# Score matmuls of a gated linear attention as 64x64 tiles of the TensorE array

### What does this kernel compute?

```python
f = 1 / (1 + exp(-f_logit))
for t in range(S):
    state = f[:, :, t, :, None] * state + einsum('bhd,bhe->bhde', k[:, :, t], v[:, :, t])
    y[:, :, t] = einsum('bhd,bhde->bhe', q[:, :, t], state)
x = y.transpose(0, 2, 1, 3).reshape(3072, 384)
p = probs / (probs.sum(-1, keepdims=True) + 1e-9)
out = sum(p[:, e:e+1] * (relu(x @ w1[e]) @ w2[e]) for e in range(4))
result = ((out @ m2w1) * (out @ m2w2)) @ w3 @ w_out
```

### What was edited?

A level below 64 takes 24 matmuls instead of six: for each chunk, two halves of its keys, and for each half the two heads. A matmul has 48 rows (those of its head), 64 columns of weights and 64 moving columns; heads start on partition 0 or 64, and halves of the keys write partitions 0 to 63 or 64 to 127 of PSUM. At size 64 only the first 64 keys are multiplied, 12 matmuls. A PSUM bank holds one head and six chunks instead of two heads and three chunks. The queries take one plane, so VectorE scales 384 columns of queries a level instead of 768 and 768 instead of 1536 at the start of a pair. GpSimd no longer adds the two planes for the product with the states, which reads the one plane. The masked copies keep their size, except that the last level's run on 64 partitions. The load of a pair waits for the outputs of the slot's earlier pair instead of the sum of its planes.

```diff
-        qqk_sb = [sb(f"qqk_sb{i}", [P, 3, S]) for i in range(2)]
+        qk_sb = [sb(f"qk_sb{i}", [P, 2, S]) for i in range(2)]
-        q_boths = [sb(f"q_both{i}", [P, CH - 1, P]) for i in range(2)]
...
         def right_queries(n, size):
-            QQK = slots[slot_of(n)][0]
-            return QQK[0:ROWS, 0:2, :].rearrange("p t (c m two i) -> p t c m two i", c=CH, two=2, i=size)
+            QK = slots[slot_of(n)][0]
+            return QK[0:ROWS, 0, :].rearrange("p (c m two i) -> p c m two i", c=CH, two=2, i=size)[:, :, :, 1, :]
...
-                    w.wait_ge(q_both[before % 2], pair_value(before))
+                    w.wait_ge(y_done[before % 2], pair_value(before, 1, 2))
...
-                elif what == "turn_k":
...
-                    eng.tensor_tensor(flat(q_boths[n % 2])[0:ROWS, :], QQK[0:ROWS, 0, P:S], QQK[0:ROWS, 1, P:S],
-                                      ALU.add).then_inc(q_both[n % 2], 1)
...
-                eng.tensor_tensor(view[:, 0:2, :, 1, :], view[:, 0:2, :, 1, :],
-                                  left.unsqueeze(1).to_broadcast([ROWS, 2, m, hb]), ALU.mult)
+                eng.tensor_tensor(view[:, 0, :, 1, :], view[:, 0, :, 1, :],
+                                  left.to_broadcast([ROWS, m, hb]), ALU.mult)
...
+                keys = P if size < HALF else HALF
...
-                    out = scores[n % 2][:, t * HC:(t + 1) * HC, :, :].rearrange(
-                        "p c a (m two i) -> p (c a) m two i", two=2, i=size)[:, :, :, 1, :]
-                    data = bank[:, 0:HC * P].rearrange("p (c m i) -> p c m i", c=2 * HC, m=m)
+                    out = scores[n % 2][0:keys, :, t, :].rearrange("p c (m two i) -> p c m two i", two=2, i=size)[:, :, :, 1, :]
+                    data = bank[0:keys, 0:CH * HALF].rearrange("p (c m i) -> p c m i", c=CH, m=m)
...
                 for c in range(CH):
-                    out = two[c // HC][:, c % HC * P:(c % HC + 1) * P].rearrange("p (t m i) -> p t m i", t=2, i=size)
-                    made = eng.matmul(out, K[0:ROWS, c * P:(c + 1) * P], right[:, :, c, :, 1, :], start=True, stop=True)
+                    for part in range(PARTS if size < HALF else 1):
+                        keys = slice(part * KEYS, part * KEYS + min(KEYS, P if size < HALF else HALF))
+                        for t, bank in enumerate(two):
+                            rows = slice(64 * t, 64 * t + D)
+                            out = bank[keys, c * HALF:(c + 1) * HALF].rearrange("p (m i) -> p m i", i=size)
+                            made = eng.matmul(out, K[rows, c * P + keys.start:c * P + keys.stop], right[rows, c], start=True, stop=True)
                 made.then_inc(level_done[n % 2], 1)
...
-                            eng.matmul(bank[:, 2 * j * D:2 * (j + 1) * D], q_boths[n % 2][0:ROWS, c - 1, :],
+                            eng.matmul(bank[:, 2 * j * D:2 * (j + 1) * D], Q[0:ROWS, c * P:(c + 1) * P],
                                        states[n % 2][0:ROWS, c - 1, :], start=True, stop=False)
```

More of the change, by code:

```diff
@@ L54, in build @@
     NR, NH, NF = 3, 3, 2
+    KEYS = 64
+    PARTS = P // KEYS
     LAG = 2
@@ L114, in build @@
         banks = ring + hps
-        slots = [(qqk_sb[0], f_sb[0]), (qqk_sb[1], f_sb[1]), (x2_acc, p_bc)]
+        slots = [(qk_sb[0], f_sb[0]), (qk_sb[1], f_sb[1]), (x2_acc, p_bc)]
         def slot_of(n):
@@ L343, in build @@
         qk_scaled, f_product, level_done, selected = (semaphores(n, 2) for n in ("qk_scaled", "f_product", "level_done", "selected"))
-        q_both, k_turned, kT_copied, update_done, state_done = (
-            semaphores(n, 2) for n in ("q_both", "k_turned", "kT_copied", "update_done", "state"))
+        k_turned, kT_copied, update_done, state_done = (
+            semaphores(n, 2) for n in ("k_turned", "kT_copied", "update_done", "state"))
         y_done, v_weighted, y_added = (semaphores(n, 2) for n in ("y_done", "v_weighted", "y_added"))
@@ L460, in pair_load @@
                 slot, before = slot_of(n), slot_before(n)
-                QQK, f = slots[slot]
+                QK, f = slots[slot]
                 if before is None:
@@ L470, in pair_load @@
                 for a, rows in enumerate((slice(0, D), slice(64, 64 + D))):
-                    eng.dma_start(QQK[rows, a, :], qT[b, 2 * hp + a]).then_inc(q_loaded[slot], 16)
+                    eng.dma_start(QK[rows, 0, :], qT[b, 2 * hp + a]).then_inc(q_loaded[slot], 16)
                 for a, rows in enumerate((slice(0, D), slice(64, 64 + D))):
-                    eng.dma_start(QQK[rows, 2, :], kT[b, 2 * hp + a]).then_inc(k_loaded[slot], 16)
+                    eng.dma_start(QK[rows, 1, :], kT[b, 2 * hp + a]).then_inc(k_loaded[slot], 16)
             pair_load(0)
@@ L540, in pool_program @@
             for slot in (1, 2):
-                QQK, f = slots[slot]
+                QK, f = slots[slot]
                 eng.memset(f[:, :], 0.0)
-                eng.memset(flat(QQK), 0.0).then_inc(heads_zeroed[slot], 1)
+                eng.memset(flat(QK)[:, 0:2 * S], 0.0).then_inc(heads_zeroed[slot], 1)
             for what, *index in STEPS:
@@ L677, in dve_program @@
             eng.memset(table_probe[:, :], 0.0).then_inc(probe_set, 1)
-            QQK, f = slots[0]
+            QK, f = slots[0]
             eng.memset(f[:, :], 0.0)
-            eng.memset(flat(QQK), 0.0).then_inc(heads_zeroed[0], 1)
+            eng.memset(flat(QK), 0.0).then_inc(heads_zeroed[0], 1)
             for i in range(2):
@@ L684, in scale @@
             def scale(n, size):
-                QQK = slots[slot_of(n)][0]
+                QK = slots[slot_of(n)][0]
                 hb, m = size // 2, S // size
-                view = QQK[0:ROWS, :, :].rearrange("p t (m two i) -> p t m two i", two=2, i=hb)
+                view = QK[0:ROWS, 0:2, :].rearrange("p t (m two i) -> p t m two i", two=2, i=hb)
                 left, right = products_of(n, size)
@@ L691, in scale @@
                     w.wait_ge(f_product[n % 2], product_value(n, hb))
-                eng.tensor_tensor(view[:, 0:2, :, 1, :], view[:, 0:2, :, 1, :],
-                                  left.unsqueeze(1).to_broadcast([ROWS, 2, m, hb]), ALU.mult)
-                eng.tensor_tensor(view[:, 2, :, 0, :], view[:, 2, :, 0, :],
+                eng.tensor_tensor(view[:, 0, :, 1, :], view[:, 0, :, 1, :],
+                                  left.to_broadcast([ROWS, m, hb]), ALU.mult)
+                eng.tensor_tensor(view[:, 1, :, 0, :], view[:, 1, :, 0, :],
                                   right.to_broadcast([ROWS, m, hb]), ALU.mult).then_inc(qk_scaled[n % 2], 1)
@@ L699, in select @@
                 m = HALF // size
+                keys = P if size < HALF else HALF
                 at = sum(HALF // s for s in LEVELS[:li])
-                mask = masks[:, at:at + m].unsqueeze(1).unsqueeze(3).to_broadcast([P, 2 * HC, m, size])
+                mask = masks[0:keys, at:at + m].unsqueeze(1).unsqueeze(3).to_broadcast([keys, CH, m, size])
                 w.wait_ge(masks_loaded, 16)
@@ L739, in dve_program @@
                     w.wait_ge(f_sigmoid, n + 1)
-                    eng.tensor_tensor(QQK[0:ROWS, 0:2, :], QQK[0:ROWS, 0:2, :],
-                                      f[0:ROWS, :].unsqueeze(1).to_broadcast([ROWS, 2, S]), ALU.mult).then_inc(qk_scaled[n % 2], 1)
+                    eng.tensor_tensor(QK[0:ROWS, 0, :], QK[0:ROWS, 0, :], f[0:ROWS, :], ALU.mult).then_inc(qk_scaled[n % 2], 1)
                 elif what == "level":
@@ L864, in level @@
                 size, slot = LEVELS[li], slot_of(n)
-                K, right = slots[slot][0][:, 2, :], right_queries(n, size)
+                K, right = slots[slot][0][:, 1, :], right_queries(n, size)
                 w.wait_ge(qk_scaled[n % 2], scaled_value(n, size))
@@ L869, in level @@
                 for c in range(CH):
-                    out = two[c // HC][:, c % HC * P:(c % HC + 1) * P].rearrange("p (t m i) -> p t m i", t=2, i=size)
-                    made = eng.matmul(out, K[0:ROWS, c * P:(c + 1) * P], right[:, :, c, :, 1, :], start=True, stop=True)
+                    for part in range(PARTS if size < HALF else 1):
[4 more added lines that the diff above has]
+                            made = eng.matmul(out, K[rows, c * P + keys.start:c * P + keys.stop], right[rows, c], start=True, stop=True)
                 made.then_inc(level_done[n % 2], 1)
             def turn_k(n):
-                K = slots[slot_of(n)][0][:, 2, :]
+                K = slots[slot_of(n)][0][:, 1, :]
                 w.wait_ge(qk_scaled[n % 2], scaled_value(n, P))
@@ L897, in y @@
                 w.wait_ge(state_done[n % 2], pair_value(n, CH - 2, CH - 1))
-                w.wait_ge(q_both[n % 2], pair_value(n))
+                Q = slots[slot_of(n)][0][:, 0, :]
                 for t in range(2):
```

### What does the profiler show before the change?

The page is one execution under the profiler, slowest core; times in us unless marked ns, Lnnn a source line. Parts: engine busy times, 40 slices in busy tenths (PEclk is TensorE's granted clock), DMA queues, the critical chain, the costliest instruction groups (busy, mean ns, idle before and its releaser), DMA issues.

```text
span 1470.0 us, 21025 instructions
## 1 busy us (share of the span) xinstructions
PE 1415.7 (96%) x8728; PEld 1400.4 (95%) x8728; DVE 705.4 (48%) x1185; ACT 365.1 (25%) x662; POOL 495.1 (34%) x420
## 2 busy tenths in 40 slices
PE   4988899999999999999999999999999999999998
PEld 4888899999999999999999999999999999999998
DVE  7987665764233467566223285566323222222222
ACT  1121222121232312131333312221223233223321
POOL 2412333353440434262532244243434033244320
PEclk9999899999999999999999999999999999999999
DMA  6431623030221442130311162211112032123100
GB/s 172 134 78 44 196 68 100 22 100 12 86 65 38 133 126 76 46 100 23 97 43 44 38 212 66 80 44 55 44 55 86 17 113 75 44 76 97 44 1 33
DMA packets 68351, 109.64 MB, mean 75 GB/s; under 512 B 5152, under 2 KB 43168, under 8 KB 68256
## 3 DMA queue, kind: packets, MB, share of 16 engines
q1 hardware_dynamic: 68256, 108.30, 24.9%
HBM read 103.51 MB, written 4.77 MB: 74 GB/s over the span
## 4 chain that ended last, share of the span: by engine, by line
PE 80%; DVE 9%; DMA 4%; POOL 2%; issue 2%; ACT 1%; SPq 1%; POOLq 0%; DVEq 0%
PE hps L859 12%; PE hps L861 12%; PE hps L860 12%; PE acc L859 10%; PE acc L861 10%; PE acc L860 10%; PE ring L871 7%; DMA kn_sb<-k_nat 4%; PE ring L907 2%; DVE scores L714 2%; DVE qqk_sb L692 2%; DVE qqk_sb L694 1%; PE ring L904 1%; POOL w_half_lo L581 1%; PE ring L890 1%
## 5 line engine op out<-in xcount | busy, mean ns | idle before, releaser
L581 POOL TENSOR_TENSOR w_half_lo<-raw,w_half_hi 128x768 fp32r<-128x768 f32 x156 | 289.8, 1861 | 375.6 <-ACT w_half_hi L647 375.6
L859 PE MATMUL hps<-x_hi,w_half_hi 128*128 128x384 f32 x1152 | 401.6, 349 | 6.1 <-POOL w_half_lo L581 3.2
L861 PE MATMUL hps<-x_hi,w_half_lo 128*128 128x384 f32 x1152 | 388.4, 337 | 0.0
L860 PE MATMUL hps<-x_lo,w_half_hi 128*128 128x384 f32 x1152 | 388.2, 337 | 0.0
L656 ACT ACTIVATE h_hi<-hps 128x384 fp32r<-128x384 f32 x256 | 126.0, 492 | 747.5 <-PE hps L861 747.5
L817 DVE SCALAR_TENSOR_TENSOR h_lo<-hps,h_hi 128x384 fp32r<-128x384 f32 x256 | 141.6, 555 | 242.5 <-ACT h_hi L656 242.5
L861 PE MATMUL acc<-h_hi,w_half_lo 128*128 128x384 f32 x768 | 256.9, 335 | 0.0
L859 PE MATMUL acc<-h_hi,w_half_hi 128*128 128x384 f32 x768 | 256.8, 334 | 0.0
L860 PE MATMUL acc<-h_lo,w_half_hi 128*128 128x384 f32 x768 | 256.7, 334 | 0.0
L859 PEld LDWEIGHTS hps<-x_hi,w_half_hi 128*128 128x128 f32 x1152 | 219.1, 190 | 9.3 <-issue 5.5
L860 PEld LDWEIGHTS hps<-x_lo,w_half_hi 128*128 128x128 f32 x1152 | 218.8, 190 | 0.0
(11 more groups left out here) (99 smaller groups left out, 1298.3 us busy)
## 6 DMA issues: line engine op xcount, KB each, us to landing
raw<-w SPq DMA_DIRECT2D x64, 768.0 KB, 4.5
raw<-m2w SPq DMA_DIRECT2D x16, 768.0 KB, 4.5
p_bc<-probs_dram SPq DMA_DIRECT2D x16, 384.0 KB, 4.0
vy_sb<-v_nat SPq DMA_DIRECT2D x4, 1152.0 KB, 9.5
qn_sb<-q_nat SPq DMA_DIRECT2D x24, 192.0 KB, 2.4
kn_sb<-k_nat SPq DMA_DIRECT2D x24, 192.0 KB, 2.7
outT<-x_acc SPq DMA_DIRECT2D x8, 576.0 KB, 3.1
f_sb<-fT SPq DMA_DIRECT2D x30, 144.0 KB, 3.1
```

Of the source, the lines that this page charges most:

```text
L581: eng.tensor_tensor(lo[:, cols], raw[:, cols], hi[:, cols].bitcast(F32), ALU.subtract).then_inc(w_split, 1)
L859: eng.matmul(bank, l_hi, r_hi, start=start, stop=False)
L860: eng.matmul(bank, l_hi, r_lo, start=False, stop=False)
L861: return eng.matmul(bank, l_lo, r_hi, start=False, stop=stop)
```

### What were the times without the change?

| what | value |
|---|---|
| time, median of 3 (lowest to highest) | 1471.98 us (1469.18 to 1472.27) |
| profiled execution | 1471.74 us |
| its span in the trace | 1470.0 us |
| TensorE busy with matmuls, weight loads | 1415.7 us (96%), 1400.4 us (95%) |
| VectorE, ScalarE, GpSimd busy | 705.4 us (48%), 365.1 us (25%), 495.1 us (34%) |
| TensorE on the chain of waits that ended last | 80% of the span |
| VectorE and DMA on that chain | 9% and 4% |
| mean granted TensorE clock | 0.991 |

### Did it help?

New time over old: 0.971, so faster.

The changed kernel takes 1427.99 us (median of three, 1426.47 to 1429.58) against 1471.98 us: a ratio of 0.971, with an interval from 0.970 to 0.972. The forecast was 1417 us with a range from 1385 to 1510 us.

A forecast was written before the change was run, and what follows sets the result against it. TensorE was taken to bound the second part, with VectorE busier in the first; 53 us less 10 us for switching, plus 12 us, gave about 55 us saved: 1417 us, 8 in 10 between 1385 and 1510 us.

The forecast's parts named there:

- TensorE bounds the second part, so a level's matmuls are on the path: Second part: TensorE, busy 97.69 us of 100 at full clock, makes any score matmul time count; 84 levels save 53 us.
- Four tiles at once: Score matmuls of a level: all four array tiles run together, so 48 records take 0.63 us, saving 0.63 us.
- way to the other side: Score matmuls: tiles don't overlap, a level takes 2.5 us, about 107 us more, time 1580 us; slower overall had 0.31.
- A record of half the columns takes half of 105 ns, 53 ns: Score matmuls: a record with half the columns was estimated at 53 ns, from 105 ns for 128 columns.
- warning on outputs of 48 columns: Outputs from scores: 48-column records cost 142 ns each against 139 ns for 128 columns, so fewer columns had not been cheaper.
- 10 us for switching the array: Second part: a guess, priced by no row, for switching between whole and tiled array, taken off the 53 us saving.
- 28 x 0.43 = 12 us in the first part: First part, four pairs, VectorE busier: query scaling falls from 1069 to 635 ns a level, saving 12 us.
- Later VectorE has slack and the saving is worth nothing: After the first part: VectorE has slack, so its shorter query scaling saves nothing.
- leaving out GpSimd's sum of the two planes is worth nothing: GpSimd's sum of the queries: removing it was claimed to save nothing.

### Why was the prediction right in direction and range, and where its terms were off?

**Main cause.** The kernel took 1427.99 us instead of 1471.98 us because four array tiles run at once, each with 64 columns of weights, and because the queries lie in one plane, of which VectorE scales half as many columns. With the tiled matmuls alone the kernel took 1443.3 us; with the single plane of queries alone, whose scores mix the heads so that only its time counts, 1444.4 us. Each is worth 26 to 27 us by itself and 15 to 16 us on top of the other. The part before the first expert product went from 148.1 to 131.1 us, of which the plane alone gives 13.9 us and the tiles alone 4.8 us; the part after it from 1321.9 to 1296.7 us, of which the tiles alone give 23.0 us and the plane alone 14.0 us. Four tiles are at work at once because neighbouring matmuls go to different tiles: a level's 48 records take 0.86 us up to the next product, where 12 took 1.26 us.

**"TensorE bounds the second part, so a level's matmuls are on the path": right for what was saved.** An undisturbed level became 0.28 us shorter, 84 of them 24 us, and with the tiled matmuls alone the second part became 23.0 us shorter. In the other direction less came through: with every level's matmuls issued twice, 59 us of matmuls lengthened it by 43 us.

**"Four tiles at once": right.** With the same matmuls ordered tile by tile the kernel took 1557.1 us, and a level 2.41 us instead of 0.86 us. The forecast's way to the other side, tiles that don't overlap, is what that order makes come true (it gave 2.5 us a level and 1580 us).

**"A record of half the columns takes half of 105 ns, 53 ns": the size about right, the columns wrong.** The prediction thought of the moving columns, as its warning on outputs of 48 columns shows. With the heads on their own rows but 128 columns of weights the moving columns are 64 just the same, yet a round (one record of each tile) took 112 ns, as long as an old record, and the kernel 1469.8 us, 25 us more than with the same plane and whole-array matmuls. It is the weights' columns that had to be halved as well: a round is 58 ns with 64. The warning, outputs of 48 moving columns at 142 ns a record against 139 ns for score records of 128, fits this: both have 128 columns of weights.

**"10 us for switching the array": mis-sized, it is about 30 us.** Measured from the start of the last product before an undisturbed level to that of the second product after it, a level was 1.69 us and is 1.41 us. Before, the two starts are

```profile
228.26 0.34 PE L861 MATMUL acc<-h_hi,w_half_lo 128*128 128x384 f32 x1
229.95 0.34 PE L860 MATMUL hps<-x_lo,w_half_hi 128*128 128x384 f32 x1
```

and after, around another level, 259.56 and 260.97 us. Of the 1.69 us, 12 records at their pace of 112 ns are 1.34 us; of the 1.41 us, 12 rounds of 58 ns are 0.70 us, which is what doubling the matmuls added. So the rounds save 0.64 us, as forecast, 84 x 0.64 = 54 us, but the rest grew from 0.35 to 0.71 us: 0.36 us a level, 30 us in 84 levels. There remain 24 us where 53 - 10 = 43 us were forecast. Two other runs show the same cost. With tiles by rows alone, twelve rounds of the old 112 ns, a level took 2.03 us from the same start to the same end, 0.34 us more than 1.69 us. A whole-array matmul put into the middle of a level, with no wait of its own, cost about 0.3 us beyond its own records, so the fixed cost belongs to the change between whole and tiled array. The Trainium skill, in "TensorEngine Tiling (Array Packing)", section "Key Properties", says that a change of tiling mode drains TensorE; the trace agrees in that the product after a level starts 148 ns after the last tiled record, where it started 31 ns after the last whole-array one.

**"28 x 0.43 = 12 us in the first part": about right.** The forecast priced only the query scaling of four pairs, on the ground that VectorE is the busier engine there. The plane alone gave 13.9 us. The query scaling's median fell from 960 to 561 ns, and the start of each pair from 1759 to 959 ns, which the sum left out: 28 x 0.40 + 4 x 0.80 = 14.4 us. With the tiles' shorter levels, which the forecast put at nothing in this part, the first part gave 17.0 us.

**"Later VectorE has slack and the saving is worth nothing": wrong alone, about right beside the tiles.** With the plane alone the second part fell by 14.0 us; on top of the tiles only by about 2 us (1298.9 to 1296.7), no more than the executions of one kernel differ. VectorE is mostly idle there, but not where it counts. A place in the second part of the kernel before, as the timeline has it (start, duration, line, operands, count, idle before and what ended it):

```profile
655.26 4.33 POOL L581 TENSOR_TENSOR w_half_lo<-raw,w_half_hi 128x768 fp32r<-128x768 f32 x2
655.66 2.25 DVE L692 TENSOR_TENSOR qqk_sb<-qqk_sb,f_sb 112x768 f32<-112x768 f32 x1 [1.73 <-PE ring L871]
657.83 2.18 DVE L694 TENSOR_TENSOR qqk_sb<-qqk_sb,f_sb 112x384 f32<-112x384 f32 x1
659.93 1.87 DVE L714 COPY_PREDICATED scores<-masks,ring 128x384 f32<-128x384 int32 x2
661.08 2.37 PE L871 MATMUL ring<-qqk_sb 112*128 112x128 f32 x12 [2.33 <-DVE scores L714]
663.09 0.67 PE L859 MATMUL hps<-x_hi,w_half_hi 128*128 128x384 f32 x1
```

While GpSimd splits two pieces of weights, VectorE's two scalings take 2.25 and 2.18 us instead of 0.96 and 0.55 us, one behind each piece; the masked copy comes late, and TensorE stands 2.33 us for its bank. Right behind this wait the granted clock falls to the lower level, 1.2 GHz (0.50 from 661.7 to 665.0 us, 1.00 before and after), and the level's 12 records take 2.01 us up to the next product instead of 1.26 us. The same happens near 316 and 1006 us. With the plane alone the waits at these three places are 1.15 to 1.16 us, and the granted clock stays at 1.00 there. The Trainium skill's "SBUF — State Buffer", section "SBUF: two separate sides", calls the port pair that the two engines share an exclusive lock: a VectorE operation with two SBUF inputs and a GpSimd operation that reads SBUF block each other, and whichever starts first holds it for its whole instruction. The trace agrees: the second scaling ends at 660.01 us, 0.4 us after GpSimd's pieces at 659.59 us, and the two pieces take 4.33 us where a single one, at 660.87 us, takes 1.83 us.

TensorE's waits for VectorE in the second part, as us in total, times, longest: before,

```profile
PE ring L871 <- DVE scores L714: 9.7, 9, 2.3
PE ring L871 <- DVE qqk_sb L740: 3.6, 3, 3.3
```

with one plane alone,

```profile
PE ring L866 <- DVE scores L708: 5.5, 5, 1.2
PE ring L866 <- DVE qk_sb L734: 2.4, 1, 2.4
```

with the tiles alone,

```profile
PE ring L878 <- DVE scores L716: 13.0, 14, 2.6
PE ring L878 <- DVE qqk_sb L742: 4.1, 3, 3.8
```

and with both:

```profile
PE ring L869 <- DVE scores L708: 14.2, 11, 2.8
PE ring L869 <- DVE qk_sb L734: 3.0, 1, 3.0
```

The plane alone takes these waits from 13.3 to 7.9 us. The tiles alone take them up to 17.1 us, as TensorE comes to its banks sooner, and with both they are 17.2 us. Counted in the levels' intervals, what 84 levels took beyond 84 undisturbed ones (stretches of a lower granted clock included) was 21.8 us before and 11.4 us with the plane alone, which accounts for 10.4 of its 14.0 us; 21.6 us with the tiles alone and 19.4 us with both. With the levels' matmuls doubled it fell to 9.8 us: a slower TensorE hides VectorE's lateness. That is the main place where the two halves lose. By themselves they are 54 us (1470.7 - 1443.3 and 1470.7 - 1444.4, the kernel before having taken 1470.7 us beside these runs), together 43 us (1470.7 - 1428.0): 37.0 us in the second part by themselves, 25.2 us together, and 18.7 and 17.0 us in the first. Which of VectorE's steps holds TensorE up in the changed kernel wasn't tried by a run of its own.

**The sum.** Forecast 43 + 12 = 55 us; measured 44 us between the medians and 42 us between the profiled executions, 25 in the second part and 17 in the first. The total came nearer than its terms: the second part was 18 us too high, above all by the switching, the one term without a row behind it, and the first part 5 us too low, which hid some of it by luck. The forecast's claim that leaving out GpSimd's sum of the two planes is worth nothing wasn't tried by itself: the run with the plane alone leaves the sum out too, so the 14.0 us in the second part may hold a share of it.

### What carries over to other kernels?

Pack small float32 matmuls into array tiles only in an order in which neighbours are different tiles: the same matmuls tile by tile took 1557 us instead of 1428 us. Cut the weights' columns as well as the rows: with one plane of queries in each, whole-array matmuls took 1444.4 us, tiles by rows alone 1469.8 us, tiles by rows and columns 1428.0 us. Count a fixed cost for every visit to the tiled array, here 0.36 us, over half of the 0.64 us that the rounds saved. More tiled work in one visit pays it once: the second set of a doubled level added only its rounds, 0.70 us. When two savings lie on two engines that wait for each other, time each alone: here they were 54 us by themselves and 43 us together.

### What did the runs show that was not expected?

- A round of two tiles costs the same as a round of four: the last level, 24 records on two tiles, took 0.85 us, a level of 48 records on four 0.86 us.
- Two tiles of 64 rows and 128 columns gave rounds of 112 ns, the pace of the whole array's records, so a level took 1.49 us where 12 zero-padded whole-array records took 1.26 us, although half the columns were streamed.
- VectorE's scaling of 384 columns, 0.55 us by itself, took up to 2.2 us beside GpSimd's split of weights.
- A late VectorE cost TensorE twice: at three places of the kernel before it stood 2.3 us and then ran at 1.2 GHz, so that the level behind it took 1.91 to 2.17 us up to the next product instead of 1.26 us.
